# A warm-up of TensorE with 23 very small matmuls in place of its last two

### What does this kernel compute?

```python
# attention, q, k, v: (4, 8, 576, 64)
q_d, k_d, v_d = (mean of every 4 tokens)
out_up = np.repeat(softmax_attention(q_d, k_d, v_d), 4, axis=2)
mask = np.abs(pos[:, None] - pos[None, :]) < 4
scores = np.where(mask, scale * np.matmul(q, k.transpose(0, 1, 3, 2)), -1e9)
attn = np.exp(scores - max); attn = attn / (sum + 1e-09)
attn_out = out_up + np.matmul(attn, v)
# MLP, x: (2304, 512), w_in: (512, 2048), w_out: (2048, 512)
h = x @ w_in
g = h * np.tanh(np.log1p(np.exp(h)))
out = g @ w_out
```

### Which lines change?

The last two dummies of the warm-up, 128 rows by 128 columns each, are left out. In their place come 23 dummies with 32 columns of weights and 32 columns of data, into the same bank. With two weight loads and two matmuls for each, TensorE's program has 84 instructions more from there to its end; nothing else is changed.

```diff
+SMALL = 32
...
+                def small_dummies(count):
+
+                    pe.wait_ge(zeroed, 3)
+                    for _ in range(count):
+                        nc.tensor.matmul(banks[0:SMALL, 4, 0:SMALL], zeros[:, 0:SMALL], zeros[:, 0:SMALL],
+                                         start=True, stop=True)
...
                 keep_busy(2, 4)
-                keep_busy(2)
+                small_dummies(23)
                 band_scores(0)
                 pooled_scores(0)
```

### What does the profiler show before the change?

One profiled execution on the slowest core, in us unless ns is written; L12 is line 12 of the kernel. 1 busy time (PEld: TensorE's weight loads), 2 busy tenths in 40 slices (PEclk: granted clock), 3 DMA queues, 4 the chain that ended last, 5 costly groups with the idle time before them and its releaser, 6 DMA issues.

```text
span 475.8 us, 10914 instructions
## 1 busy us (share of the span) xinstructions
PE 464.7 (98%) x4288; PEld 413.9 (87%) x4288; DVE 242.8 (51%) x509; ACT 229.0 (48%) x485; POOL 188.8 (40%) x248
## 2 busy tenths in 40 slices
PE   7799999999999999999999999999999999999996
PEld 5679989989999988889988989999899999998885
DVE  4864644646565536565355354676733444435440
ACT  2877656726454434653354544665464444433001
POOL 4787898613332133232222022534566666620000
PEclk9999999999999999999999999999999999999999
DMA  8999531234133422441011131221113111000001
GB/s 242 296 337 371 155 84 58 84 89 156 50 86 115 112 73 66 154 112 61 23 36 59 61 117 54 57 60 68 35 51 115 45 44 45 1 1 30 37 1 67
DMA packets 26035, 44.10 MB, mean 93 GB/s; under 512 B 2944, under 2 KB 12416, under 8 KB 25984
## 3 DMA queue, kind: packets, MB, share of 16 engines
q1 hardware_dynamic: 25984, 43.40, 29.4%
HBM read 38.67 MB, written 4.72 MB: 91 GB/s over the span
## 4 chain that ended last, share of the span: by engine, by line
PE 90%; DMA 2%; ACT 2%; DVE 2%; SPq 2%; issue 1%; POOL 1%; DVEq 0%; ACTq 0%
PE banks L931 41%; PE banks L916 26%; PE banks L1058 12%; PE banks L873 2%; DMA v_in<-in_v 2%; PE banks L854 2%; PE banks L828 2%; PE banks L798 2%; PE banks L838 1%; PE banks L813 1%; SPq L453 0%; SPq L447 0%; ACT L1656 0%; DVE banks L1195 0%; SPq L435 0%
## 5 line engine op out<-in xcount | busy, mean ns | idle before, releaser
L931 PE MATMUL banks<-w_out_high,g_high 128*128 128x512 f32 x288 | 115.1, 400 | 0.5 <-ACT stage L1485 0.5
L931 PE MATMUL banks<-w_out_low,g_high 128*128 128x512 f32 x288 | 113.3, 393 | 0.0
L931 PE MATMUL banks<-w_out_high,g_low 128*128 128x512 f32 x288 | 112.2, 390 | 0.0
L638 POOL TENSOR_TENSOR prob<-prob,small 128x432 f32<-128x432 f32 x24 | 21.9, 914 | 179.5 <-DVE small L1174 179.5
L916 PE MATMUL banks<-x_high,w_in_high 128*128 128x384 f32 x256 | 88.4, 345 | 0.4 <-DVE x_low L1202 0.2
L916 PE MATMUL banks<-x_high,w_in_low 128*128 128x384 f32 x256 | 86.2, 337 | 0.0
L916 PE MATMUL banks<-x_low,w_in_high 128*128 128x384 f32 x256 | 85.9, 336 | 0.0
L1265 DVE CAST g_high<-banks 128x384 fp32r<-128x384 f32 x72 | 39.9, 554 | 72.7 <-ACT banks L1477 68.8
L931 PEld LDWEIGHTS banks<-w_out_high,g_low 128*128 128x128 f32 x288 | 54.1, 188 | 12.2
L931 PEld LDWEIGHTS banks<-w_out_high,g_high 128*128 128x128 f32 x288 | 54.1, 188 | 10.4 <-ACT stage L1485 1.0
L931 PEld LDWEIGHTS banks<-w_out_low,g_high 128*128 128x128 f32 x288 | 54.2, 188 | 8.1
(11 more groups left out here) (112 smaller groups left out, 747.2 us busy)
## 6 DMA issues: line engine op xcount, KB each, us to landing
v_win<-in_v_win SPq DMA_DIRECT2D x24, 256.0 KB, 2.9
v_in<-in_v SPq DMA_DIRECT2D x32, 168.0 KB, 3.6
k_t<-in_k SPq DMA_DIRECT2D x16, 290.0 KB, 4.1
q_t<-in_q SPq DMA_DIRECT2D x24, 192.0 KB, 3.6
k_win<-in_k_win SPq DMA_DIRECT2D x20, 216.0 KB, 3.6
w_in_raw<-in_w_in SPq DMA_DIRECT2D x16, 256.0 KB, 8.0
w_out_raw<-in_w_out SPq DMA_DIRECT2D x16, 256.0 KB, 6.5
sides_raw<-in_w_in SPq DMA_DIRECT2D x16, 256.0 KB, 3.0
```

Of the source, the lines that this page charges most:

```text
L638: nc.gpsimd.tensor_tensor(x, x, s["inv"][:, 0:W].rearrange("p (t o) -> p t o", o=1).broadcast_to([P, W, KW]), ALU.mult).then_inc(band_norm ...
L931: last = nc.tensor.matmul(acc[:, t], x[:, g % GB, rows], w[:, tile], start=(f == 0 and i == 0), stop=(f == FT - 1 and i == 2))
```

### How fast was the old version?

| | before |
|---|---|
| time, median of 3 runs | 477.56 us (475.46 to 477.89) |
| time of the profiled execution | 477.56 us |
| its span in the profile | 475.8 us |
| TensorE matmuls busy | 464.7 us (98%), 4288 records |
| VectorE, ScalarE, GpSimd busy | 51%, 48%, 40% |
| waits that the warm-up's matmuls show | 1.3 us, on VectorE's clearing |
| DMA queue for instructions | 34 packets, 0.56 MB |

### What was predicted before the run?

TensorE was taken to set the time after the start, and the chain through v_in's transfer the start; 0 us for the warm-up and -0.3 us for a moved pause, less spillover, gave 477.3 us, range 475.6 to 479.4.

### Did it help?

The kernel needs nearly the same time, 0.41% more.

| | before | after |
|---|---|---|
| time, median | 476.54 us (475.19 to 478.79, 20 runs) | 478.86 us (476.77 to 481.85, 20 runs) |
| ratio to before | | 1.0041, 95% interval 1.0028 to 1.0055 |
| profiled execution, its span | 477.56 us, 475.8 us | 477.70 us, 475.9 us |
| mean granted clock in the profile | 1.000 | 0.996 |

The kernel is slower by 0.4%, about 2 us. The spans can't be subtracted; what can be read are the waits inside each.

A forecast was written before the change was run, and what follows sets the result against it.

The forecast's parts named there:

- the warm-up's own delay: Start of the kernel: first scores 0 to 1.8 us later, absorbed by waiting for k_t and GpSimd's idle time; 0 us at the end.
- the pauses without a named wait of 1.17 and 0.33 us: TensorE at 17.3 us, off the chain, and 24.83 us, on it; taken as waits on its program at fixed distances.
- the 0.33 us pause: TensorE at 24.83 us, on the chain; would move 42 matmuls earlier, among dummies before unit 2's transposes; -0.3 us, less spillover.
- the 1.17 us pause: TensorE at 17.3 us, off the chain; would move 42 matmuls earlier onto the first transposes, still within the slack.
- The 2.61 us that GpSimd idled for v_in: GpSimd's wait for the v_in transfer landing at 19.5 us, before unit 2's transposes; counted as slack for later first scores.
- the steady stretch: After the start, TensorE busy for all of 60 us; no such pause seen there, so a shift moves nothing.

### Why was the prediction wrong?

The measured time, 478.86 us, lay inside the range (475.6 to 479.4 us), but the forecast was a change of nothing, 0.3 us faster on paper, and the kernel became 0.41% slower (interval 0.28% to 0.55%).

The main cause is where TensorE's waits for its own program fall. The program arrives in packets of 16 KB, about 256 steps each, while from 12 to 33 us the DMA engines are full. With 84 instructions more in TensorE's program, counted as steps here, one such packet comes due just ahead of the transposes of unit 2, which lie on the path that sets the end. In the profiled execution of the changed kernel GpSimd had their operand ready at 22.22 us, the packet ended at 22.29 us and TensorE went on at 23.86 us, 1.64 us late; before it started 0.14 us behind GpSimd. That the longer program does it, and not the small matmuls in the warm-up, was shown from two sides: two dummies with equally narrow weights and no added steps kept the time (ratio 1.0005, 0.9988 to 1.0021), and 84 steps of small matmuls put in at 12 us, with the warm-up untouched, cost the same as the change (1.0052, 1.0031 to 1.0072). There the wait was spread otherwise: TensorE stood 3.33 us for the first packet in unit 3's scores, which held GpSimd up, and began unit 2's transposes 1.28 us behind GpSimd. With the 84 steps put in as semaphore increments, the pause ahead of unit 2's transposes was there too, 2.66 us, though the increments themselves took 9.30 us and so the time says nothing. With 12 narrow dummies, 40 steps more instead of 84, the profile shows no idle time ahead of those transposes and the ratio was 1.0012 (0.9991 to 1.0033). That fits, but the interval doesn't exclude a loss in proportion to the steps, and the profiled execution was the slowest of its kernel. How much of the loss is the wait itself and how much the fall of the clock that comes with it stays open.

Point by point:

- That the warm-up's own delay reaches nothing: right, as far as tested. The small matmuls took 1.86 us, within the 0.9 to 2.7 us allowed, and the first scores came 0.61 us later. No run had this delay without the steps; with two longer narrow dummies and no added steps the scores began 0.30 us earlier than before.
- That the pauses without a named wait of 1.17 and 0.33 us are waits on the program, at fixed distances in it: right, as far as traces can tell. Fifteen such restarts in eight kernels came 1.37 to 1.77 us after the end of a 16 KB packet, and 124 or 125 matmul records lie between one and the next.
- That the 0.33 us pause would move among the dummies ahead of unit 2's transposes "where TensorE waits anyway" and so leave the chain, -0.3 us: this is the step that failed. The place was right, the size was not. I moved a pause of 0.33 us with its length. Its length is not a property of the place, but the packet's arrival less the moment at which TensorE needs it. The need moved from 24.83 us to 21.93 us, the end of the dummies, so 2.9 us earlier, and the arrival only from 23.79 to 22.29 us, 1.5 us earlier. The pause became 1.93 us, of which 1.64 us lay behind GpSimd's result and so on the chain. In two profiled variants that kept the 84 steps, with wider dummies before unit 0's or before unit 2's transposes, TensorE started 2.42 and 2.70 us behind GpSimd.
- That the 1.17 us pause would fall on the first transposes and stay off the chain: not quite. Counted back 42 records from its place before, it falls into unit 3's scores, and there it stood, 0.50 us long. With it and half clock from 15.86 to 19.27 us the softmax of units 2 and 3 came late enough for GpSimd to wait 1.14 us for VectorE. The 2.61 us that GpSimd idled for v_in in the profile of before were taken as given; after, that wait was 1.36 us. The slack depends on when v_in lands.
- The fall of the clock wasn't considered. Of the changed kernel's 20 executions 17 had a mean clock below 0.997, median 478.95 us; the three at 1.000 took 476.77, 476.91 and 477.77 us, within the range of before (475.19 to 478.79 us). Three more without a fall, in the variant with wider dummies before unit 2's transposes, took 476.58 to 477.87 us. So on record the loss shows only together with a fall. Of the executions of before 3 of 21 and 6 of 26 were below 0.997, with medians of 477.73 and 477.15 us against 476.95 and 476.62 us of the others. What share is the clock's and what the wait's stays open: both can follow from the same pauses, and filling the idle time with wider dummies, before unit 0's or before unit 2's transposes, left the time at 1.0046 both times.
- That the steady stretch doesn't change: right. From the products behind unit 4's scores on (33.12 and 33.24 us), the rest took 442.7 us in both profiles.

Added up from the rows of the two profiles, with the earlier landing of v_in left aside: +1.14 us for the late softmax, +1.50 us for the program's wait (1.64 us behind GpSimd against 0.14 us before), less 0.33 us for the second pause and 0.88 us for the third pause and the matmuls split by it (the stretch from unit 4's scores to the next products took 1.66 us before and 0.78 us after). That gives about +1.4 us, against 2.3 us between the medians. The rest is open; the sum takes one execution for all. That the measured time still lay inside the range is owed to the width of the range.

### What carries over to other kernels?

Where an engine runs hundreds of short instructions while the DMA engines are full, look for pauses for which the profile names no wait and compare them with the instruction packets. What decides is which work stands behind the edge of the next block, that is of the next packet's 256 steps. Adding or removing instructions ahead of it moves that edge against the work; here 84 were enough. When you move such a pause, work out its new length from the packet's arrival and the new moment of need, and check what a wait attributed to another engine hides. A dummy made of fewer, longer matmuls costs fewer steps: two narrow ones of 256 columns in place of the 23 left the program as long as before, and the time too (1.0005).

### What did the runs show of the hardware?

- A step that TensorE has to wait for started 1.37 to 1.77 us after the end of its 16,384-byte packet. The first such wait ended at 14.7 to 18.7 us, with 217 to 219 matmul records ahead of it in the kernels whose warm-up adds no increments; with their weight loads these are 434 to 438 steps. If some 75 other steps are added, an estimate that makes it two blocks of 256, this is the start of the third block. The Trainium skill ("Runtime: NRT & Kernel Launch", section "Instruction fetch mechanics") says that blocks of 16 KiB hold 256 instructions and that crossing into the next is mostly hidden. The sizes agree with the 124 and 125 records between pauses. Hidden it was in the steady stretch before (TensorE busy for all of the 60 us from 100 to 160 us, DMA share 0.32), but not from 14 to 33 us with the DMA engines full (share 1.05 to 1.09): there TensorE stood up to 3.33 us at once. The same section of the Trainium skill also gives TensorE room for 2048 instructions; pauses at three edges in a row, 256 steps apart, don't fit that.
- 84 increments of a semaphore by TensorE took 9.30 us, 110 ns each, with nothing beside them.
- Small matmuls of 32 by 32 took 40 ns a record in the warm-up of the changed kernel (1.86 us for 46), and 36 to 53 ns in three other profiles.
